# Bonus terms of a recurrent attention block: two elementwise products moved from GpSimd to VectorE, and the sum over dims from the end of a round to the gap between the turns of y

## The diff under test

GpSimd no longer multiplies r by u and then by k. VectorE does both products, with the same shapes and in place, directly followed by the sum over dims, and all three operations stand in slot 5 of round n, behind VectorE's other work of that slot. The sum leaves slot 8. The semaphore between the two engines goes away, VectorE waits itself for the landing of r and k and, once, for u. GpSimd keeps the low parts of a*b and the decayed states.

```diff
--- before.py
+++ after.py
@@ -248,8 +248,7 @@
     dve_o = sem("dve_o")
 
     pool_link = sem("pool_link")
-    pool_ruk, pool_lo, pool_dec = (
-        sem("pool_" + x) for x in ("ruk", "lo", "dec"))
+    pool_lo, pool_dec = (sem("pool_" + x) for x in ("lo", "dec"))
 
     HEAD = ((0, D), (HALF, HALF + D))
     ROWS = ((0, HALF), (HALF, P))
@@ -628,7 +627,13 @@
             join(32).then_inc(dve_t, 1)
 
         def bonus(m):
-            e.wait_ge(pool_ruk, m)
+            ruk = nrk[:, 0]
+            e.wait_ge(rk_in, 16 * m)
+            ln.inc(nc.vector.tensor_tensor(ruk, ruk, ub[:].unsqueeze(2).to_broadcast([P, 2, GB, PAIRS * D]), ALU.mult))
+            ln.wait()
+            ruk = ruk.rearrange("t o b c -> t (o b c)")
+            ln.inc(nc.vector.tensor_tensor(ruk, nrk[:, 1].rearrange("t o b c -> t (o b c)"), ruk, ALU.mult))
+            ln.wait()
             e.wait_ge(act_dg, 2 * m)
             nc.vector.tensor_reduce(coef[:], nrk[:, 0].rearrange("t o b (p d) -> t (o b p) d", d=D),
                                     mybir.AxisListType.X, ALU.add).then_inc(dve_coef, 1)
@@ -674,10 +679,12 @@
             middle_state()
         elif slot == 5 and n < NG:
             left_of_first_state()
+            bonus(n + 1)
         elif slot == 5 and ahead:
             pair_products(n + 1)
             if n > NG:
                 block_products()
+            bonus(n + 1)
         elif slot == 7:
             if n >= EARLY:
                 x_lo(0, PT)
@@ -689,18 +696,9 @@
         elif slot == 8 and ahead:
             first_updates(n + 1)
             first_scores(n + 1)
-            bonus(n + 1)
 
 
     def pool_round(e, lp, n, g, slot):
-
-        def bonus_terms(m):
-            e.wait_ge(rk_in, 16 * m)
-            ruk = nrk[:, 0]
-            lp.inc(nc.gpsimd.tensor_tensor(ruk, ruk, ub[:].unsqueeze(2).to_broadcast([P, 2, GB, PAIRS * D]), ALU.mult))
-            lp.wait()
-            ruk = ruk.rearrange("t o b c -> t (o b c)")
-            nc.gpsimd.tensor_tensor(ruk, nrk[:, 1].rearrange("t o b c -> t (o b c)"), ruk, ALU.mult).then_inc(pool_ruk, 1)
 
         if slot == 2 and n >= NG:
             e.wait_ge(pe_L, 2 * n + 2)
@@ -709,9 +707,6 @@
             nc.gpsimd.tensor_tensor(dec[:], state[:, g],
                                     spread(PROD[HALF][:].rearrange("p (q j) -> p q j", j=2)[:, :, 0], 2 * HD),
                                     ALU.mult).then_inc(pool_dec, 1)
-        elif slot == 5 and n + 1 < ROUNDS:
-            e.wait_ge(dve_t4, n + 2)
-            bonus_terms(n + 1)
 
 
     def pe_ff1(pe, m, todo, par):
@@ -1109,6 +1104,7 @@
         nc.vector.memset(zeros[:], 0.0).then_inc(dve_zeros, 1)
         nc.vector.memset(warm[:, 0], 0.0).then_inc(dve_pad, 1)
         dve_round(dve, ln, 0, 0, -1, 0)
+        dve.wait_ge(u_in, 16)
         for n in range(ROUNDS):
             for slot in range(SLOTS):
                 dve_round(dve, ln, n, n % NG, slot, n // NG % 2)
@@ -1215,7 +1211,6 @@
         lp.inc(nc.gpsimd.tensor_tensor(mtmp[:, :, 0], mtmp[:, :, 0], mtmp[:, :, 1], ALU.add))
         lp.wait()
         nc.gpsimd.tensor_copy(mask[:], mtmp[:, :, 0]).then_inc(setup_pool, 1)
-        pool.wait_ge(u_in, 16)
         for n in range(ROUNDS):
             for slot in range(SLOTS):
                 for m, f in ends(*slot_before(n, slot), "b") if n >= NG else []:
```

## What the kernel has to compute

```python
for t in range(S):                       # attention, per batch and head
    cur = u * k[t] outer v[t]            # the bonus: u scales the present step only
    y[t] = r[t] @ (state + cur)
    state = w[t][:, None] * state + k[t] outer v[t]
x = y laid out as (B * S, H * D)
x = (x @ w1) * (x @ w2) @ w3 @ w_out     # first feed-forward
h = x @ w_in                             # second feed-forward
out = (h * clip(h + 3, 0, 6) / 6) @ w_out2
```

## The kernel as it stood

| | |
|---|---|
| time, median of 3 runs (lowest to highest) | 852.67 us (852.56 to 852.87) |
| profiled execution: its time / its span | 853.95 us / 852.2 us |
| TensorE matmul busy | 839.2 us, 98% |
| VectorE busy | 498.5 us, 58% |
| ScalarE busy | 343.5 us, 40% |
| GpSimd busy | 111.5 us, 13% |
| granted TensorE clock, mean | 0.995 of full speed |

### Its profile

One profiled execution on the slowest core, in us unless ns is written; L12 is line 12 of the kernel. 1 busy time (PEld: TensorE's weight loads), 2 busy tenths in 40 slices (PEclk: granted clock), 3 DMA queues, 4 the chain that ended last, 5 costly groups with the idle time before them and its releaser, 6 DMA issues.

```text
span 852.2 us, 19091 instructions
## 1 busy us (share of the span) xinstructions
PE 839.2 (98%) x8235; PEld 670.2 (79%) x8235; DVE 498.5 (58%) x633; ACT 343.5 (40%) x678; POOL 111.5 (13%) x86
## 2 busy tenths in 40 slices
PE   9989999999999999999999999999999999999998
PEld 5556778778778777788888888888888888888886
DVE  7868879789798888881354533433433433433332
ACT  2546454453552452552344433333323333333222
POOL 1110323423413323321000000000000000000000
PEclk9989999999999999999999999999999999999999
DMA  9934315045034043103002001001001001000001
GB/s 330 344 80 118 73 49 120 27 94 118 25 98 97 26 118 83 39 27 148 39 1 111 1 1 38 1 0 38 1 1 37 1 1 37 0 0 37 0 0 38
DMA packets 12270, 51.02 MB, mean 60 GB/s; under 512 B 1856, under 2 KB 1984, under 8 KB 10464
## 3 DMA queue, kind: packets, MB, share of 16 engines
q1 hardware_dynamic: 11904, 48.83, 19.7%
q10 hardware_dynamic: 288, 1.05, 0.3%
HBM read 45.16 MB, written 4.72 MB: 59 GB/s over the span
## 4 chain that ended last, share of the span: by engine, by line
PE 83%; DVE 12%; issue 2%; DMA 1%; ACT 1%; DVEq 0%; ACTq 0%
PE bank L948 23%; PE bank L734 19%; PE bank L970 11%; PE bank L747 9%; PE HB L970 8%; DVE X L538 5%; PE PT L970 4%; PE HB L310 2%; PE HB L331 2%; PE bank L821 1%; DVE T L542 1%; DVE XR L622 1%; DMA X<-in_rkT 1%; PE HB L320 1%; PE HB L365 1%
## 5 line engine op out<-in xcount | busy, mean ns | idle before, releaser
L1151 DVE SCALAR_TENSOR_TENSOR graw<-gt,bank 128x512 f32<-128x512 f32 x95 | 65.3, 688 | 169.3 <-ACT gt L1058 169.3
L1058 ACT ACTIVATE gt<-bank 128x512 f32<-128x512 f32 x95 | 56.8, 598 | 179.3 <-PE bank L948 179.3
L734 PE MATMUL bank<-xh,w12h 128*128 128x512 f32 x288 | 114.8, 399 | 0.3 <-DVE ab L774 0.3
L734 PE MATMUL bank<-xh,w12l 128*128 128x512 f32 x288 | 114.3, 397 | 0.0
L734 PE MATMUL bank<-xl,w12h 128*128 128x512 f32 x288 | 113.8, 395 | 0.0
L948 PE MATMUL bank<-zh,wih 128*128 128x512 f32 x288 | 112.0, 389 | 0.0
L948 PE MATMUL bank<-zl,wih 128*128 128x512 f32 x288 | 112.0, 389 | 0.0
L948 PE MATMUL bank<-zh,wil 128*128 128x512 f32 x288 | 112.0, 389 | 0.0
L1153 DVE TENSOR_TENSOR gl<-graw,gh 128x512 fp32r<-128x512 f32 x95 | 65.8, 692 | 66.4 <-ACT gh L1062 66.4
L1062 ACT ACTIVATE gh<-graw 128x512 fp32r<-128x512 f32 x95 | 60.0, 632 | 72.0 <-DVE graw L1151 72.0
L538 DVE TENSOR_TENSOR X<-X,T 128x1024 f32<-128x1024 f32 x60 | 83.6, 1394 | 2.9 <-ACT XR L432 0.5
(11 more groups left out here) (139 smaller groups left out, 1476.5 us busy)
## 6 DMA issues: line engine op xcount, KB each, us to landing
nrk<-in_rk SPq DMA_DIRECT2D x11, 768.0 KB, 7.5
X<-in_rkT SPq DMA_DIRECT2D x20, 384.0 KB, 7.2
nv<-in_vp SPq DMA_DIRECT2D x12, 512.0 KB, 4.1
out_y<-osb SPq DMA_DIRECT2D x18, 256.0 KB, 2.1
W<-in_wT SPq DMA_DIRECT2D x22, 192.0 KB, 3.5
w<-in_w3T SPq DMA_DIRECT2D x8, 512.0 KB, 9.4
w12raw<-in_w SPq DMA_DIRECT2D x3, 1024.0 KB, 14.8
wiraw<-in_w_in SPq DMA_DIRECT2D x1, 3072.0 KB, 11.0
```

Of the source, the lines that this page charges most:

```text
L734: last = nc.tensor.matmul((pa if kind == "a" else pb)[:, :], lhs, (xh, xl, xh)[part][par][:, kk, :], start=(i == 0), stop=(i == UP // 2 - 1))
L1058: nc.scalar.activation(gt[:], hb[f % 2][:, :], ACT.Relu, bias=3.0).then_inc(act_t, 1)
L1151: nc.vector.scalar_tensor_tensor(graw[:], gt[:], 6.0, hb[f % 2][:, :], ALU.min, ALU.mult).then_inc(dve_g, 1)
```

## Timing with the edit

The kernel now needs 0.77% more time.

| | before | after |
|---|---|---|
| time, median of 4 runs (lowest to highest) | 852.76 us (852.56 to 852.87) | 859.34 us (859.21 to 859.40) |
| profiled execution: its time / its span | 853.95 / 852.2 us | 859.4 / 857.7 us |
| VectorE / GpSimd busy | 498.5 / 111.5 us | 505.7 / 70.6 us |
| granted TensorE clock, mean | 0.995 | 0.995 |

The ratio is 1.0077, 95% interval 1.0060 to 1.0095: 6.6 us more. The traces stand 5.5 us apart, because the profiled execution of before was itself 1.2 us above its median.

A forecast was written before the change was run, and what follows sets the result against it. The prediction took TensorE, busy 98% of the span, as the bound. Its terms, -1.2 (later rounds) + 1.4 (round 0) - 0.9 (round 1), gave about -0.7 us: 852.3 us, range 850.3 to 854.6.

The forecast's parts named there:

- The step of the sum that failed: Later rounds: slot 5 grows 1.3 us, mostly swallowed by the idle 1.08 us ahead of the low part of x.
- -1.2 us was forecast: Later rounds: second scores come some 0.7 us earlier, so TensorE's small waits, about 1.2 of 3.0 us, should go.
- Round 0 was right: Round 0: 2.9 us added meet 1.44 us idle; first scores come 1.4 us late, second 0.5 us late.
- round 1 was not: Round 1: the idle 3.42 us holds all the added work, and up to 0.9 us is won.
- The prices were right: VectorE, slot 5: products about 1.0 us each, sum 0.94 us; later rounds' comparison gives back about 1.6 us.
- The rival of the prediction: Early rounds: first scores 1.4 us late in each of two, nothing won later, 855.4 us; slower had chance 0.22.

The follow-up runs named there:

- the two halves: Changed kernel with GpSimd products and slot 8 sum restored in rounds 0 to 2 (ratio to before 1.0026), or in rounds 3 to 10 (1.0018).

## Review

### Why the prediction was wrong

The prediction was a time of 852.3 us, in effect no change; measured were 859.34 us against 852.76 us, 6.6 us slower.

- **Main cause, which the prediction left out and so put at nothing: the sum over dims also frees the buffer into which the next r and k are loaded.** Moved from the end of the round to slot 5, it releases that 768 KB load directly behind the loads of w and of the transposed r and k instead of 2.4 us later. Landing takes 9.9 us instead of 7.5, and TensorE stands still within its score matmuls, with no semaphore to wait for: 4.2 us in the trace where it was 2.0, which moves the work behind the two stalls by 2.5 us. In the kernel before, with a second buffer that lets the load alone start early, the stall in round 1 was 3.1 us and the time 2.4 us longer; the second stall, in round 7, did not come there. In the changed kernel, with the load alone held back, the stalls fell to 0.2 us and the loss from 6.6 to 2.1 us. These 4.5 us are probably more than the load's share, since the stall of 2.0 us that the kernel before has went away as well.
- **How the load stops TensorE is not shown by a run, but the traces point one way.** All twenty stalls of TensorE without a releaser in the traces of the eight kernels, of 0.2 to 3.3 us, end 1.2 to 1.6 us after a 16 KB packet on the same instruction queue is over. In round 7 this packet comes at 243 us before the change and at 249 us after it, when the data burst is nearly over, and TensorE goes on at 251.76 us; so it probably ran out of instructions. The Trainium skill, "Runtime: NRT & Kernel Launch", section "Instruction fetch mechanics", says that each engine fetches its instructions in 16 KiB blocks by a DMA queue of its own and that this is mostly hidden; the trace agrees with the block size (61 packets, 1.00 MB), and here a wait of 3.25 us was not hidden.
- **The step of the sum that failed: the idle 1.08 us of VectorE ahead of the low part of x (an operand of the feed-forward) was taken as room for most of what slot 5 gains.** It was a link of the chain, a*b multiply on VectorE, its high part on ScalarE (0.63 us), copy of x on ScalarE (0.47 us), and it was 1.08 us again after the change. From VectorE's sum for the middle state to the multiply, slot 5 grew from 7.08 to 8.22 us, and that 1.14 us went through to the first scores of the next round, for which TensorE waits about 0.8 us in rounds 5, 7 and 9. Against the 0.4 us that the second scores used to wait in the same rounds, this is 0.4 us net each, about 1.3 us, where -1.2 us was forecast.
- **Round 0 was right, round 1 was not.** The first scores of round 1 were prepared 1.25 us late (forecast 1.4) and the second scores came 0.40 us late (forecast 0.5). In round 1 the 3.42 us of idle time before the new state shrank to 0.69 us, as it should, and VectorE got to the second scores of round 2 0.8 us sooner after the first. The forecast counted 0.9 us for this, but there was next to nothing to win: TensorE's waits for second scores before the change lie in rounds 1, 5, 7 and 9, none in round 2.
- **The prices were right.** Both products took 0.95 and 0.96 us (1.0 each), the sum 0.95 us, and the comparison fell from 1.82 to 0.23 us once GpSimd's second product was gone. The Trainium skill, "SBUF — State Buffer", section "SBUF: two separate sides", says that a VectorE operation that has two SBUF inputs or runs in a two-port mode and a GpSimd operation lock each other out of a shared port for a whole instruction. The trace agrees: a VectorE product of two inputs, 0.96 us alone, took 1.95 us when GpSimd's low part of a*b had started 0.16 us before it, and the comparison ended with GpSimd's product; whether the comparison ran in such a mode, no row shows.
- **The rest of the loss.** The traces lie 5.5 us apart. Beside 2.5 us behind the stalls and 1.3 us in rounds 5, 7 and 9, they differ by 0.9 us at the end, behind the last stores, and by 0.6 us at the first scores of round 0, before any moved operation runs (0.1 to 1.9 us there in the other traces); that leaves 0.2 us. The 0.9 us stand in each of the four kernels whose page has one more instruction packet (18 on that queue where the others have 17), and in no other; the step from the packet to the time is not shown. The remaining 1.2 us of the 6.6 us is that the profiled execution of before was slower than its median.
- **The rival of the prediction**, first scores 1.4 us late in each of two early rounds with nothing won later, 855.4 us, had the sign right and one of the two delays, but neither the load nor the later rounds.

What stays open: no run took the work on VectorE alone, without any change in the stalls. With the load held back the kernel was 2.1 us slower than before the change, but it had also lost the 2.0 us stall, so the price of that work is probably above 2.1 us; by how much was not measured. The stall itself isn't the same in every execution: with the change in the later rounds alone it was 0.59 us in round 1, where the kernel before, with the same work up to there, had 1.96 us. This and the 0.9 us at the end would bring the losses of the two halves, 2.2 and 1.5 us, near the 6.6 us of the whole; single traces are all that says so.

### What to carry to other kernels

When an operation moves, list every semaphore that it raises: an operation that is the last reader of a buffer also sets when the next load starts, and a load that comes early can cost more than the operation. Idle time on an in-order engine is room only if what ends it doesn't itself hang on what is put in front; follow the releaser one step further back before spending it. A wait that the profile puts down to "issue" between two equal instructions deserves a look at what the DMA queues carry at that moment, the instruction queues too. And a run that takes a cause away can take away more than the change had added: here the kernel before had a stall of its own, and only a run that adds the cause to it gave the price.

### What the runs showed of the hardware

TensorE's granted clock fell in round 1, where TensorE had stood still. In the changed kernel it was at the lower of its two levels, 1.2 GHz, for most of the stretch from 52 to 58 us, behind the stall of 3.25 us; with the load held back, and a stall of 0.17 us, it stayed at full speed (windows: PE, PEld, DVE, ACT, POOL busy, clock, DMA share, GB/s; changed kernel, then load held back):

```profile
52.00:58.00 6.00, 5.54 (x46) 3.38 (x47) 4.37 (x4) 1.92 (x4) 0.00 (x0) 0.56 0.01 3
```

```profile
52.00:58.00 6.00, 5.53 (x164) 3.65 (x167) 5.22 (x7) 4.36 (x11) 0.00 (x0) 1.00 0.02 5
```

The trace of the kernel before has the lower clock as well: over 46 to 58 us the mean is 0.72 both before and after the change, so the clock explains little of the loss between these two traces. But it means that the kernel before pays for the same transfers: with the load held back the second scores of round 2 came 1.4 us earlier than before the change, for all the longer VectorE work. It also goes with the spread of the kernel before over 6 us: its executions with a mean granted clock of 1.000 took 850.7 to 852.7 us, those with 0.994 took 856.3 to 856.8 us.

The stalls follow an instruction queue. In the changed kernel the 16 KB packet ahead of the long stall of round 1 is over at 51.13 us, and TensorE goes on at 52.47 us (queue, packets, MB, share; 49.7 to 51.2 us):

```profile
q8 instruction: 1, 0.02, 5.8%
```
